# Attention in front of two expert layers: weighted values, denominators and hash bits as float32 products in two column tiles

## The diff under test

The weighted values, the denominators and the bits become float32 products (unsplit operands). Each is a pair: the left half of the queries goes to output partitions 0 to 63, the right half to 64 to 127, with 64 columns of weights each (two column tiles of the array). They stand in one stretch between the interleaved scores and maxima of one head and those of the next. The exponentials' high and low parts are gone; GpSimd adds the six tiles of exponentials instead, and one pair of products with ones sums over partitions. q and k are transposed by the host, so TensorE's transposes are gone. The bits are staged in SBUF and go to their places by DMA. The splitting of the first weights and of the first inputs of the dense layer moves partly from GpSimd to ScalarE. The core of the diff:

```diff
-LAG = 4
-RING = 4
-WIDE = HALF + 2
-ON_DVE = (1, 2)
+RING = 8
+COLS = HALF + 1
+V_BUFS = 3
 
 
...
+HEAD = [("PV", -1, 3), ("PV", -1, 4), ("BITS", 2, 0), ("PV", -1, 5),
+        ("SCORES", 0, 0), ("MAX", 1, 0), ("SCORES", 0, 1), ("MAX", 1, 1), ("SCORES", 0, 2), ("MAX", 1, 2),
+        ("SCORES", 0, 3), ("MAX", 1, 3), ("SCORES", 0, 4), ("MAX", 1, 4), ("SCORES", 0, 5), ("MAX", 1, 5),
+        ("PV", 0, 0), ("PV", 0, 1), ("DEN", -1, 0), ("PV", 0, 2), ("MAX_T", 1, 0)]
+
+
...
+                rows = slice(0, P if h >= 2 else D)
+                sp.dma_start(qk_T[h % 2][rows, :], qk_t[h][rows, :]).then_inc(qk_loaded[h % 2], 16)
...
+            def copy_bits(h):
+                i = h % 3
+                sp.wait_ge(s_["bits_done"], h + 1)
+                sp.wait_ge(s_["others_ready"], 2)
+                if h >= 3:
+                    sp.wait_ge(s_["st_done"], QT * (h - 2))
+                for dst, row in ((qb[i], 0), (kb[i], K_BITS)):
+                    sp.dma_start(dst[BIT_ROW:BIT_ROW + 2 * BITS, :].bitcast(F32), stage[row:row + 2 * BITS, :])\
+                        .then_inc(bits_copied[i], 16)
+
...
-            def low_probs(n):
-
-                pool.wait_ge(s_["p_hi_ready"], n + 1)
-                if n >= RING:
-                    pool.wait_ge(s_["pv_done"], n - RING + 1)
-                pool.tensor_tensor(p_lo[:, n % RING, :, 0:HALF], probs[:, n % RING, :].rearrange("p (b n) -> p b n", b=2),
-                                   p_hi[:, n % RING, :, 0:HALF].bitcast(F32), ALU.subtract)\
-                    .then_inc(s_["p_lo_pool"], 1)
-
...
+            def add_probs(h, i):
+
+                n = QT * h + i
+                pool.wait_ge(s_["exp_done"], n + 1)
+                part = probs[:, n % RING, :, 0:HALF]
+                total = sums[:, h % 2, :].rearrange("p (b n) -> p b n", b=2)
+                if i == 1:
+                    if h >= 2:
+                        pool.wait_ge(s_["den_done"], h - 1)
+                    before_it = probs[:, (n - 1) % RING, :, 0:HALF]
+                else:
+                    pool.wait_ge(*summed(h, i - 1))
+                    before_it = total
+                pool.tensor_tensor(total, before_it, part, ALU.add).then_inc(s_["sum_step"], 1)
+
...
-                act.activation(hi[:, :].rearrange("p (b n) -> p b n", b=2), psum("T", h, 0), ACT.Copy)\
-                    .then_inc(s_["hi_done"], 1)
-
...
             def exponential(n):
...
-                act.activation(probs[:, n % RING, :].rearrange("p (b n) -> p b n", b=2), psum("SCORES", n // QT, n % QT),
+                    act.wait_ge(s_["pv_done"], n - RING + 1)
+                    act.wait_ge(*summed(*divmod(n - RING, QT)))
+                act.activation(probs[:, n % RING, :, 0:HALF], psum("SCORES", n // QT, n % QT),
                                ACT.Exp, scale=float(D) ** -0.5).then_inc(s_["exp_done"], 1)
 
...
-            def high_probs(n):
-
-                act.wait_ge(s_["exp_done"], n + 1)
-                if n >= RING:
-                    act.wait_ge(s_["pv_done"], n - RING + 1)
-                act.activation(p_hi[:, n % RING, :, 0:HALF], probs[:, n % RING, :].rearrange("p (b n) -> p b n", b=2),
-                               ACT.Copy).then_inc(s_["p_hi_ready"], 1)
+            def eps_term(h):
+
+                act.wait_ge(s_["pv_done"], QT * h + QT)
+                act.activation(eps_sum[:, h % 2:h % 2 + 1], banks[:, 6, HALF:COLS], ACT.Copy, scale=EPS / S)\
+                    .then_inc(s_["eps_ready"], 1)
 
             def outputs(h):
 
-                act.wait_ge(s_["pv_done"], QT * h + QT)
-                act.activation(eps_sum[:, h % 2:h % 2 + 1], banks[:, 6, HALF:HALF + 1], ACT.Copy, scale=EPS / S)\
-                    .then_inc(s_["eps_ready"], 1)
+                pair, u = divmod(h, 2)
                 act.wait_ge(s_["eps_ready"], h + 1)
-                if h >= 4:
-                    act.wait_ge(s_["xt_ready"], (h - 4) // 2 + 1)
-                act.activation(o_den[h % 4][:, :].rearrange("p (b n) -> p b n", b=2), ps_o, ACT.Identity,
-                               bias=eps_sum[:, h % 2:h % 2 + 1]).then_inc(s_["od_ready"], 1)
+                if pair >= 2:
+                    act.wait_ge(s_["xt_ready"], pair - 1)
+                for b in range(2):
+                    rows = slice(b * D, b * D + D)
+                    act.activation(o_sb[pair % 2][u * D:u * D + D, b * HALF:b * HALF + HALF], banks[rows, 6, 0:HALF],
+                                   ACT.Identity, bias=eps_sum[rows, h % 2:h % 2 + 1]).then_inc(s_["od_ready"], 1)
+
+            def denominators(h):
+
+                act.wait_ge(s_["den_done"], h + 1)
+                if h >= 2:
+                    act.wait_ge(s_["den_loaded"], 64 * (h // 2))
+                act.activation(den_sb[h % 2][:, :], ps_den, ACT.Identity, bias=eps_sum[:, 2:3]).then_inc(s_["den_ready"], 1)
+
...
                 dve.wait_ge(s_["pj_done"], h + 1)
-                if h == 1:
-                    dve.wait_ge(s_["rows_ready"], 2)
-                if h >= 3:
-                    dve.wait_ge(s_["st_done"], QT * (h - 2))
-                for dst, row in ((qb[i], 0), (kb[i], K_BITS)):
-                    rows = slice(row, row + 2 * BITS)
-                    done = dve.tensor_scalar(dst[BIT_ROW:BIT_ROW + 2 * BITS, :].rearrange("p (b n) -> p b n", b=2),
-                                             psum("BITS", h, 0)[rows], thr[rows, 0:1], thr[rows, 1:2],
-                                             ALU.is_ge, ALU.mult)
+                if h >= 2:
+                    dve.wait_ge(*bits_there(h - 1))
+                for b in range(2):
+                    rows = slice(b * D, b * D + BIT_ROWS)
+                    done = dve.tensor_scalar(stage[0:BIT_ROWS, b * HALF:b * HALF + HALF], ps_bits[rows, :],
+                                             thr[rows, 0:1], thr[rows, 1:2], ALU.is_ge, ALU.mult)
                 done.then_inc(s_["bits_done"], 1)
 
...
             for h in range(HEADS):
+                a, b = h + 1, h + 2
+                if b < HEADS:
+                    bits(b)
+                if a < HEADS:
+                    for t in range(5):
+                        maximum(a, t)
+                if b < HEADS:
+                    low_qk(b)
+                if a < HEADS:
+                    maximum(a, 5)
+                    row_maxima(a)
                 if h % 2 and h >= 3:
                     inverse_den(h // 2 - 1)
-                for t in range(QT):
-                    if h + 1 < HEADS:
-                        maximum(h + 1, t)
-                    if t == 0 and h + 2 < HEADS:
...
             def prepare(kind, h, i):
 
-                to = take(kind, h, i)
-                if kind == "T":
-                    pe.wait_ge(qk_loaded[h % 2], 32 * (h // 2 + 1))
-                    for t in range(QT):
-                        mm = pe.transpose(to[:, t // 3, t % 3 * P:t % 3 * P + P],
-                                          qk_nat[h % 2][:, t, :, :].rearrange("p a d -> p (a d)"), ident[:, :])
-                    mm.then_inc(s_["tq_done"], 1)
-                elif kind == "BITS":
-                    pe.wait_ge(s_["lo_done"], h + 1)
+                if kind == "BITS":
+                    pe.wait_ge(qk_loaded[h % 2], 32 if h < 2 else 16 * (h // 2 + 2))
+                    if h:
+                        pe.wait_ge(s_["bits_done"], h)
+                    if h >= 4:
+                        pe.wait_ge(s_["den_ready"], h - 3)
                     for b in range(2):
-                        half = slice(b * HALF, b * HALF + HALF)
-                        pe.matmul(to[:, b, :], pw[0][:, :], hi[:, half], start=True, stop=False)
-                        pe.matmul(to[:, b, :], pw[0][:, :], lo[:, half], start=False, stop=False)
-                        mm = pe.matmul(to[:, b, :], pw[1][:, :], hi[:, half], start=False, stop=True)
+                        mm = pe.matmul(ps_bits[b * D:b * D + D, :], pw[:, :], qk_T[h % 2][:, b * HALF:b * HALF + HALF],
+                                       start=True, stop=True)
                     mm.then_inc(s_["pj_done"], 1)
...
-            def weighted(n, b):
-
-                h, t = n // QT, n % QT
-                if b == 0:
-                    pe.wait_ge(*low_ready(n))
-                    if t == 0:
-                        pe.wait_ge(s_["v_ready"], h + 1)
-                        if h:
-                            pe.wait_ge(s_["od_ready"], h)
-                width = HALF if b else WIDE
-                high, low = (x[:, n % RING, b, 0:width] for x in (p_hi, p_lo))
-                to = banks[:, 6 + b, 0:width]
-                pe.matmul(to, v_hi[h % 2][:, t, :], high, start=(t == 0), stop=False)
-                pe.matmul(to, v_hi[h % 2][:, t, :], low, start=False, stop=False)
-                mm = pe.matmul(to, v_lo[h % 2][:, t, :], high, start=False, stop=(t == QT - 1))
-                if b:
-                    mm.then_inc(s_["pv_done"], 1)
+            def weighted(h, t):
+
```

(95 more changed lines are left out.)

305 lines of the change are left out of this document (122 added, 183 removed).

## The computation

```python
q_bits = (np.einsum('bhsd,dk->bhsk', q, proj) > 0).astype(np.int64)
k_bits = (np.einsum('bhsd,dk->bhsk', k, proj) > 0).astype(np.int64)
...
mask = q_bucket[:, :, :, None] == k_bucket[:, :, None, :]
scores = scale * np.matmul(q, k.transpose(0, 1, 3, 2))
scores = np.where(mask, scores, -1000000000.0)
scores = scores - np.max(scores, axis=-1, keepdims=True)
attn = np.exp(scores)
attn = attn / (np.sum(attn, axis=-1, keepdims=True) + 1e-09)
return np.matmul(attn, v).astype(np.float32)
```

## Baseline

| | before |
|---|---|
| time, median of 3 runs | 651.9 us (648.15 to 652.45) |
| time of the profiled execution | 651.76 us |
| its span in the profile | 650.0 us |
| TensorE (PE) busy | 632.9 us, 97% |
| PE's weight loads busy | 568.1 us, 87% |
| VectorE (DVE) busy | 395.6 us, 61% |
| ScalarE (ACT) busy | 320.2 us, 49% |
| GpSimd (POOL) busy | 246.1 us, 38% |
| mean granted TensorE clock | 0.985 of full |
| share of PE in the chain that ended last | 93% |

### One profiled run, no edit

How to read it: one execution, slowest core, us unless ns; L and a number is a source line. 1 busy time by engine, 2 the same in 40 slices (tenths; PEclk the granted TensorE clock), 3 DMA queues, 4 the chain that set the end, 5 groups by cost and what they waited for, 6 DMA issues and landing times.

```text
span 650.0 us, 9214 instructions
## 1 busy us (share of the span) xinstructions
PE 632.9 (97%) x3454; PEld 568.1 (87%) x3454; DVE 395.6 (61%) x612; ACT 320.2 (49%) x463; POOL 246.1 (38%) x201
## 2 busy tenths in 40 slices
PE   7899999999999999999999999999999999999996
PEld 7699999999999998888888888888888888999995
DVE  5887787878788862446432466546864336666551
ACT  3477777777777777444434333343333311433430
POOL 5145487777777779109020020000000436221111
PEclk9999999999999999999999999999999968999999
DMA  6753565666664304333016000006555149999000
GB/s 154 182 128 96 140 152 143 152 161 162 155 157 119 100 14 136 96 110 97 1 20 256 1 0 2 0 17 258 195 194 195 66 165 358 395 347 331 18 12 26
DMA packets 69790, 86.29 MB, mean 133 GB/s; under 512 B 34422, under 2 KB 44662, under 8 KB 69746
## 3 DMA queue, kind: packets, MB, share of 16 engines
q1 hardware_dynamic: 66738, 81.27, 41.9%
q0 software_dynamic: 1280, 3.65, 1.6%
q10 hardware_dynamic: 1728, 0.79, 0.5%
HBM read 59.27 MB, written 8.44 MB: 104 GB/s over the span
## 4 chain that ended last, share of the span: by engine, by line
PE 93%; DVE 3%; DMA 1%; issue 1%; ACT 1%; POOL 0%; POOLq 0%; DVEq 0%; ACTq 0%
PE banks L1361 20%; PE banks L1353 20%; PE banks L1496 9%; PE banks L1517 7%; PE banks L1280 5%; PE banks L1313 5%; PE banks L1315 5%; PE banks L1314 5%; PE banks L1297 5%; PE banks L1298 5%; PE banks L1261 2%; DVE row_max L921 1%; PE banks L1268 1%; PE banks L1270 1%; PE banks L1269 1%
## 5 line engine op out<-in xcount | busy, mean ns | idle before, releaser
L570 POOL TENSOR_TENSOR probs_lo<-probs,probs_hi 128x768 fp32r<-128x768 f32 x64 | 108.2, 1708 | 52.8 <-ACT probs_hi L741 52.7
L1353 PE MATMUL banks<-x_hi,w_split 128*128 128x512 f32 x384 | 126.1, 389 | 0.0
L1361 PE MATMUL banks<-w_split,g_hi 128*128 128x512 f32 x384 | 118.5, 390 | 0.0
L1100 DVE SCALAR_TENSOR_TENSOR g<-g,banks 128x512 f32<-128x512 f32 x48 | 33.0, 687 | 126.4 <-ACT g L826 126.4
L921 DVE TENSOR_REDUCE row_max<-banks 128x1 f32<-128x768 f32 x96 | 88.9, 954 | 28.7 <-PE banks L1280 28.7
L823 ACT ACTIVATE g<-banks 128x512 f32<-128x512 f32 x48 | 28.7, 598 | 157.2 <-PE banks L1353 157.2
L733 ACT ACTIVATE probs<-banks 128x768 f32<-128x768 f32 x96 | 77.6, 809 | 54.8 <-PE banks L1298 54.7
L1353 PEld LDWEIGHTS banks<-x_hi,w_split 128*128 128x128 f32 x384 | 72.1, 188 | 14.9
L1361 PEld LDWEIGHTS banks<-w_split,g_hi 128*128 128x128 f32 x384 | 71.7, 188 | 14.7
L741 ACT ACTIVATE probs_hi<-probs 128x768 fp32r<-128x768 f32 x96 | 80.7, 842 | 0.0
L1361 PE MATMUL banks<-w_split,g_lo 128*128 128x512 f32 x192 | 74.7, 389 | 0.0
(11 more groups left out here) (172 smaller groups left out, 1114.8 us busy)
## 6 DMA issues: line engine op xcount, KB each, us to landing
expert_w<-in_moe_w SPq DMA_DIRECT2D x32, 1024.0 KB, 7.3
w_raw<-in_moe_w_in SPq DMA_DIRECT2D x16, 256.0 KB, 4.1
w_raw<-in_moe_w_out SPq DMA_DIRECT2D x16, 256.0 KB, 4.7
qk_nat<-in_q SPq DMA_DIRECT2D x16, 192.0 KB, 4.2
v_nat<-in_v SPq DMA_DIRECT2D x16, 192.0 KB, 3.9
q_lo_hi_T<-qk_hi_T SPq DMA_DIRECT2D x16, 192.0 KB, 3.5
q_lo_hi_T<-qk_lo_T SPq DMA_DIRECT2D x16, 192.0 KB, 3.9
rden_rows<-den_rows SPq DMA_DIRECT2D x8, 384.0 KB
```

Of the source, the lines that this page charges most:

```text
L570: pool.tensor_tensor(p_lo[:, n % RING, :, 0:HALF], probs[:, n % RING, :].rearrange("p (b n) -> p b n", b=2), p_hi[:, n % RING, :, 0:HALF]. ...
L1353: mm = pe.matmul(banks[:, g % 2, 0:BN], w, x, start=(c == 0 and i == 0), stop=(c == KC - 1 and i == 2))
L1361: mm = pe.matmul(banks[:, 2 + t, :], g, W[:, j, part, :], start=(j == 0 and i == 0), stop=(j == FT - 1 and i == 2))
```

## A guess before measuring

TensorE was taken to set the attention's time: 2.5 us less a head, 39 us over 16 heads, plus perhaps 2 us in the start, 41 us hardly reached in full after small waits, giving 612 us, range 598 to 632.

## Measured

New time over old: 1.0344, so slower.

| | before | after |
|---|---|---|
| time, median | 651.9 us (648.15 to 652.45) | 673.8 us (672.08 to 674.36, 4 runs) |
| profiled execution, its span | 651.76, 650.0 us | 673.99, 671.9 us |
| PE busy | 632.9 us, 97% | 616.5 us, 92% |
| share of PE in the chain that ended last | 93% | 69% |
| mean granted TensorE clock | 0.985 | 0.965 |

The ratio of after to before is 1.0344 (95% interval 1.0301 to 1.0387): 3.4% slower. From the first product of the dense layer to the first expert product it is 282.1 us before and 282.5 us after, so all 21 us lie in the attention: 7.8 us in the start, 13.6 us in the 16 heads (233.4 before, 247.0 us after).

The account below looks back on a forecast made before the run.

Parts of the forecast that it names:

- the landing of the copies: In the heads: low parts cross by DMA before the next maxima; no landing time given, only small waits allowed.
- the length of a head: Attention heads on TensorE: 14.7 us less 8.17 removed plus 5.7 for eight pairs, giving 12.2 us.
- the low parts of q and k must still cross by DMA: Within a head: they must cross before the next head's maxima, and the first exponential waits behind them; no time given.
- it fits, but narrowly: Heads of 12.2 us: VectorE estimated at 9.3, GpSimd 8.5 to 11, ScalarE 7.4 us.
- small waits: Attention: allowed for, so that the sum of 41 us is hardly reached in full.
- a sum of 41 us: Attention: expected gain, 39 us over 16 heads plus perhaps 2 us in the start.
- The forecast had it 2 us shorter: Start of the kernel: loses two passes through the transposes, perhaps 2 us.
- The term for the pairs: Heads on TensorE: eight float32 pairs, 0.71 us for 384 columns, 5.7 us a head if column tiles run side by side.
- the strongest case against the forecast: Heads' pairs: column tiles run one after the other, 11.4 us a head, 91 us more, near 700 us; one chance in nine.

Follow-up runs that it names:

- the best version: Changed kernel with load split, head 2's load earlier, early weights' splitting and first inputs' rounding moved behind the last exponential: 639.0 us, ratio 0.9820.

## Afterwards

### Why the prediction was wrong

The forecast was 612 us (598 to 632), the measured time 673.8 us, 62 us more. Two steps of the forecast failed. It gave the landing of the copies no price, which decided the direction and cost 25 us; and it took the length of a head from the products' start-to-start times alone, which was 1.8 us a head too short and is the larger part of what the best version still lacks.

**The main cause: a broadcast load that kept a few DMA engines busy, and a kernel that had begun to wait for its copies.** Every second head the inverse denominators are loaded from DRAM, 384 KB, as one transfer whose outermost dimension is 2. The DMA trace shows a tail at 49 GB/s, about a tenth of the sixteen engines at work, and what is issued behind it lands late: the loads of q and k took 14.0 us from issue to landing. Written as two transfers of 64 rows the tail is gone, the loads take 4.8 us, and the kernel took 648.6 us: this one edit is worth 25 us, and turns the loss into no measurable difference (ratio 0.9977, 0.9952 to 1.0003). The page "DMA: Bandwidth & Descriptors" of the Trainium skill, section "Why a DMA increments its semaphore by 16 and not by 1", gives the rule: the number of engines is the largest up to 16 that divides the slowest dimension of both sides. By it that load runs on 2 engines and each half on 16; the trace agrees with its 49 GB/s and its tenth, though the records don't name the engines.

**The tail was in the trace before.** The kernel before has the same load and the same 49 GB/s, and there the same edit changes nothing (652.2 us, ratio 1.0020, 0.9999 to 1.0041). There TensorE had 14.7 us of work a head and copies were issued early in a head; it never waited for a DMA in a head. The change shortened TensorE's work and moved the making of the low parts of q and k from behind the first maximum to behind the fifth, from 2.7 to 7.1 us behind the head's first maxima product. The prediction named that chain ("the low parts of q and k must still cross by DMA", "it fits, but narrowly"), gave it no landing time, and priced it with all else at 1 to 2 us of "small waits" (a sum of 41 us, cut to 40). That is the step that failed first: in the changed kernel TensorE's waits for copies in the heads came to 14.9 us. A look at the DMA by slices in the trace before would have shown the tail.

**The clock paid too.** Over 80 to 230 us TensorE's granted clock was 0.95 after against 1.00 before; behind two waits of 2.2 and 1.9 us with 2.4 us of products between them, products took 0.52 us instead of 0.34, the half-speed level of 1.2 GHz. With the load split the clock there was 1.00:

```profile
80.00:230.00 150.00, 124.59 (x616) 78.17 (x614) 94.93 (x104) 68.56 (x103) 97.96 (x53) 0.95 0.54 134
```

```profile
80.00:230.00 150.00, 136.77 (x719) 83.99 (x719) 110.01 (x121) 80.44 (x117) 115.53 (x63) 1.00 0.59 151
```

The columns are the window, its length, then busy us of PE, PEld, DVE, ACT and POOL, clock, DMA share and GB/s; the first line is the changed kernel, the second the one with the load split. The clock's share of the 25 us was not separated.

**The start.** The forecast had it 2 us shorter; the scores began at 29.4 us instead of 21.6. The load for head 2 stood behind the low parts of head 1, and the bits of head 2, placed ahead of the first scores, waited 7.2 us for it. Issued earlier it brought the scores back to 21.9 us and gave 4.9 us alone (668.9 us) and 3.7 us beside the other edit (644.9 us); most of the rest went to a longer head 0.

**The head itself: 12.2 us forecast, 14.0 us with both edits (the load split, and the load for head 2 issued earlier).** The term for the pairs was a little high: the forecast took 0.71 us each, side by side, and they cost 0.65 us. With the weighted values' pairs forced into one column tile such a pair took 0.64 us more and the kernel 692.0 us, so the strongest case against the forecast, tiles one after the other, did not come about. What was missing from the sum is time between the products. In the version with both edits TensorE is idle for 13.2 of the 150 us from 80 to 230 us, 1.3 us a head. First, a maxima unit waits for the exponentials just before it, because there are three PSUM pairs, so that a step of scores and maxima takes 1.2 us for 1.05 us of products (10.5 us of waits in total). Second, the row maxima come late (9.7 us of waits, 2.2 of them in the start): GpSimd's additions hold up VectorE's subtraction, which now reads both inputs from SBUF (0.96 us alone, up to 2.6 us beside an addition). With three of five additions left out these waits fell to 5.9 us and the kernel took 639.5 instead of 644.9 us. Third, each trip into column tiles and back costs about 0.34 us, seen when the pairs were spread over the head (14.65 us a head, 649.9 us), and a head has two. Rearranging ScalarE (648.75 us) or VectorE (645.2 us) moved the waits and won nothing. The other engines' busy times fit a head, as forecast (GpSimd's, the longest, come to about 11 us); their order does not.

**The splitting moved to ScalarE.** The forecast gave it no time. In the middle of the exponentials it made four odd heads 15.1 instead of 14.0 us; behind them the kernel took 642.1 us, and 639.0 us with the first inputs' splitting moved too. The head lengths account for 3.4 of these 5.9 us; the rest lies within what the runs spread.

The sum: from 673.8 us 25.2 for the load, 3.7 for the start, 5.9 for the two splittings leave 639.0 us, 27 us above the forecast. In the profiled execution of that version the heads come to as much: heads 1 to 12 take 13.9 to 14.5 us where 12.2 was forecast (23.5 us together), head 0 takes 18.1 us (5.9 us), and the last three heads, which prepare less, are 2.7 us shorter than forecast. How the 1.8 us of a usual head divide between trips and waits was measured only roughly: 0.34 us a trip in another order of the units, 0.4 us for three additions. Why head 0 still takes 18 us, with a 3 us wait for the copies and a slow clock, was not tried further.

So the change is worth 1.8% (639.0 against 651.0 us, ratio 0.9820, 0.9801 to 0.9840), once the load, the start and ScalarE's order are mended, where 6% was forecast.

### What to carry to other kernels

Before making the bottleneck engine faster, look at the DMA by slices for stretches where a few engines work on alone: here such a tail was free as long as nobody waited, and it was the first thing met when the head got shorter. Look at the outermost dimension of every transfer, of a broadcast above all: here 2 outermost gave the tail, and 64 outermost removed it. When a sum of busy times says that the others "fit", check the longest loop of waits between two engines (here PSUM pair, exponential, next maxima) and where a copy's landing stands against its first reader, in its worst case rather than its median.

### What the runs showed of the hardware

- A 384 KB load with an outermost dimension of 2 moved at 49 GB/s in its tail, beside 200 to 400 GB/s in the bursts; the loads of q and k issued behind it landed after 8.7 to 14.6 us, and after 3.8 to 6.2 us with that load split.
- Two float32 products of 385 columns in two column tiles took 0.65 us together, and 0.64 us more in one tile. Changing between the full array and column tiles and back cost about 0.34 us.
- VectorE's subtraction of two SBUF tensors (128x768) took 0.96 us alone and up to 2.6 us beside GpSimd's additions. With one input in PSUM it took 0.96 us beside GpSimd as well.
- Behind two waits of 2.2 and 1.9 us with 2.4 us of products between them TensorE ran at its 1.2 GHz level: 0.52 us a product for 0.34.
